# Attention scores in a fused attention and MLP kernel: 64x32 matmuls, one for each head, in place of 128x64 matmuls of two heads

### What is the reference?

```python
# x: (8, 8, 512, 64), state: (8, 8, 32, 64)
scores = scale * np.matmul(x, state.transpose(0, 1, 3, 2))
...
a = softmax(scores); xread = np.matmul(a, state)
scores2 = scale * np.matmul(state, x.transpose(0, 1, 3, 2))
...
a2 = softmax(scores2); sread = np.matmul(a2, x)
attn_out = np.concatenate([xread, sread], axis=2)
# the 8 batches' 544 rows each, 512 columns:
x = ((x @ w1) * (x @ w2) @ w3) @ w_out          # d_ff 1024
h = x @ w_in                                     # d_ff 2048
return (h * relu6(h + 3) / 6) @ w_out2
```

### Which lines change?

Each head has a matmul of its own over its own 64 partitions (row half `h % 2`) and 32 columns, so the zeros of `stT` are no longer multiplied. A head's result goes to the 32 output partitions `row_of(g, h)`: its own number in group 0, and in group 1 the number with its lowest bit flipped. The eight heads of a batch thus use the eight pairs of a row half and a column quarter once each. The pieces that are multiplied with these rows later are stored in the same order, and the copy of the second read takes its columns by the same order. In the batches that a loop computes (4 to 7) one 128x128 transpose of `ident` into `att` stands ahead of the scores.

```diff
+        def row_of(g, h):
+            return h ^ g
...
-                dst = sw_dram[2 * cc:2 * cc + 2, h % 4, BG * gb:BG * (gb + 1), :, h // 4, :]
+                dst = sw_dram[2 * cc:2 * cc + 2, row_of(h // 4, h % 4), BG * gb:BG * (gb + 1), :, h // 4, :]
...
                         last = dve.tensor_copy(dst[rows, 2 * g:2 * g + 2, u, :],
-                                               own[rows, :, h2 * NS:(h2 + 1) * NS])
+                                               own[rows, :, row_of(g, h2) * NS:(row_of(g, h2) + 1) * NS])
...
                 pe.wait_ge(scores_in, 5 * DMA * (u + 1))
+                if not isinstance(u, int):
+                    pe.transpose(att[:, 0, 0:P], ident[:, :], ident[:, :])
                 xs = x_one if isinstance(u, int) and u == 1 else xT
                 for g in range(G):
-                    for pair in range(2):
-                        rows = slice(pair * D, (pair + 1) * D)
-                        k = 2 * g + pair
-                        last = pe.matmul(att[rows, g, :], stT[:, k, rows], xs[:, k, :],
-                                         start=True, stop=True)
+                    for h in range(4):
+                        rows = slice(h % 2 * D, (h % 2 + 1) * D)
+                        cols = slice(h * NS, (h + 1) * NS)
+                        own = row_of(g, h)
+                        k = 2 * g + h // 2
+                        last = pe.matmul(att[own * NS:(own + 1) * NS, g, :], stT[rows, k, cols],
+                                         xs[rows, k, :], start=True, stop=True)
                     last.then_inc(filled[g], 1)
```

### What does the profiler show before the change?

One profiled execution on the slowest core, in us unless ns is written; L12 is line 12 of the kernel. 1 busy time (PEld: TensorE's weight loads), 2 busy tenths in 40 slices (PEclk: granted clock), 3 DMA queues, 4 the chain that ended last, 5 costly groups with the idle time before them and its releaser, 6 DMA issues.

```text
span 1218.3 us, 18948 instructions
## 1 busy us (share of the span) xinstructions
PE 1206.1 (99%) x7052; PEld 1042.1 (86%) x7052; DVE 750.4 (62%) x1058; ACT 547.7 (45%) x854; POOL 220.8 (18%) x327
## 2 busy tenths in 40 slices
PE   8999999999999999999999999999999999999998
PEld 5667777788878788898899988999889998889997
DVE  4666555465858665375678645787456983567632
ACT  6754435332432422235645455554555544555432
POOL 0000000026868788670000000000000000000000
PEclk9999999999999999999999999999999999999999
DMA  9965353538777755748686776867767677776697
GB/s 306 342 210 180 126 165 121 160 131 260 243 247 251 266 205 207 281 147 264 191 258 183 217 229 193 258 184 217 225 196 236 206 217 225 192 209 186 193 307 298
DMA packets 159539, 265.95 MB, mean 218 GB/s; under 512 B 20960, under 2 KB 47584, under 8 KB 157408
## 3 DMA queue, kind: packets, MB, share of 16 engines
q1 hardware_dynamic: 141312, 247.53, 64.6%
q10 hardware_dynamic: 18144, 17.31, 4.1%
HBM read 196.61 MB, written 68.16 MB: 217 GB/s over the span
## 4 chain that ended last, share of the span: by engine, by line
PE 95%; DVE 2%; DMA 1%; issue 1%; ACT 1%; ACTq 0%; DVEq 0%
PE acc L1498 26%; PE acc L1374 15%; PE ab L1386 14%; PE ab L1480 14%; PE att L1480 11%; PE acc L1359 3%; PE att L1316 2%; PE ab L1531 2%; PE acc L1547 2%; PE att L1286 1%; PE att L1269 1%; PE att L1306 1%; PE ab L1269 1%; PE ab L1396 1%; PE att L1323 1%
## 5 line engine op out<-in xcount | busy, mean ns | idle before, releaser
L1498 PEld LDWEIGHTS acc<-ring,slot 128*128 128x128 f32 x2688 | 323.2, 192 | 0.3
L1498 PE MATMUL acc<-ring,slot 128*128 128x256 f32 x2688 | 323.3, 283 | 0.0
L1374 PE MATMUL acc<-mid,wb 128*128 128x512 f32 (+1 forms) x864 | 198.8, 379 | 0.2 <-DVE mid L1099 0.2
L1152 DVE SCALAR_TENSOR_TENSOR slot<-keep,slot 128x1024 fp32r<-128x1024 f32 x112 | 137.3, 1226 | 99.6 <-ACT slot L869 99.6
L1386 PE MATMUL ab<-at,sw 128*128 128x512 f32 x768 | 191.5, 396 | 1.3 <-ACT stage_a L781 1.3
L1480 PE MATMUL ab<-xc,ring 128*128 128x512 f32 x768 | 190.5, 389 | 0.1
L869 ACT ACTIVATE slot<-keep 128x1024 fp32r<-128x1024 f32 x112 | 118.8, 1061 | 145.2 <-PE acc L1498 145.1
L1374 PEld LDWEIGHTS acc<-mid,wb 128*128 128x128 f32 x864 | 155.2, 188 | 31.9 <-issue 1.8
L1386 PEld LDWEIGHTS ab<-at,sw 128*128 128x128 f32 x768 | 141.2, 188 | 38.9 <-issue 7.8
L1480 PEld LDWEIGHTS ab<-xc,ring 128*128 128x128 f32 x768 | 143.8, 188 | 30.0 <-ACT x2a L882 0.3
L1480 PE MATMUL att<-xc,ring 128*128 128x512 f32 x576 | 146.1, 389 | 0.0
(11 more groups left out here) (124 smaller groups left out, 1287.1 us busy)
## 6 DMA issues: line engine op xcount, KB each, us to landing
ring<-combos SPq DMA_DIRECT2D x512, 256.0 KB, 2.9
combos<-comb_out SPq DMA_DIRECT2D x64, 512.0 KB, 3.2
raw<-sw_scratch SPq DMA_DIRECT2D x232, 64.0 KB, 2.1
sw_scratch<-stage_a ACTq DMA_DIRECT2D x39, 256.0 KB, 4.2
xR<-in_x SPq DMA_DIRECT2D x8, 1024.0 KB, 6.7
x_scratch<-ystage SPq DMA_DIRECT2D x8, 1024.0 KB, 5.1
xT<-in_x_t SPq DMA_DIRECT2D x7, 1024.0 KB, 7.5
sw_scratch<-stage_b ACTq DMA_DIRECT2D x25, 256.0 KB, 3.9
```

The lines of the kernel that those rows point to most:

```text
L1152: dve.scalar_tensor_tensor(here[:, :, 1, :], g[:, 2 * j:2 * j + 2], 1.0 / 6.0, here[:, :, 0, :].bitcast(F32), ALU.mult, ALU.subtract).then ...
L1374: last = pe.matmul(acc[:, o, 0:cols], w, r, start=m == 0 and i == 0, stop=m == MA - 1 and i == 2)
L1498: last = pe.matmul(dst, w, r, start=fresh and k == 0 and o % 2 == 0 and nth == 0, stop=k == MA - 1 and nth == 2, skip_group_check=True)
```

### How fast was the old version?

| | |
|---|---|
| time, median of 3 runs (lowest to highest) | 1222.13 us (1221.2 to 1223.01) |
| profiled execution, its own time | 1220.08 us |
| its span in the trace | 1218.3 us |
| TensorE matmul (PE) busy | 1206.1 us (99% of the span) |
| TensorE weight load (PEld) busy | 1042.1 us (86%) |
| VectorE (DVE) busy | 750.4 us (62%) |
| ScalarE (ACT) busy | 547.7 us (45%) |
| GpSimd (POOL) busy | 220.8 us (18%) |
| chain that ended last | PE 95%, DVE 2%, DMA 1%, issue 1%, ACT 1% |
| granted TensorE clock, mean | 0.999 of full speed |

### Did it help?

Run time stayed within half a per cent, down by 0.38%.

The changed kernel takes 1216.24 us (median of 9 executions, 1214.24 to 1220.33) against 1221.2 us for the kernel before (9 executions, 1220.77 to 1223.01, measured beside it). The ratio, taken over all executions, is 0.9962, with a 95% interval of 0.9948 to 0.9977: 4.6 us less, between 2.8 and 6.4 (the two medians lie 5.0 us apart). Measured once more on another occasion it was 1216.07 against 1221.04 us, ratio 0.9964, interval 0.9952 to 0.9976. The prediction was 1217.6 us, 4.5 us under the 1222.13 us that stood as the time before.

The account below looks back on a forecast made before the run. TensorE was taken to bound the kernel at the scores: 0.7 us less in each of eight batches gives 5.6 us, against 0.6 to 0.8 us for transposes, net about 4.5 us. Forecast 1217.6 us, range 1214.8 to 1223.8.

Parts of the forecast that it names:

- Two records in turn, 0.86 us, and 0.3 us for the drain and the starts.: Scores' burst: eight array parts side by side, 2 x 0.43 us plus an estimated 0.3, so 1.15 us in place of 1.86.
- the allowance: Scores' burst: 0.3 us added, by the author's estimate, for the drain and for starting sixteen records.
- the first, which the prediction feared hidden: First batch's burst, near 19 us: its share of the 5.6 us from eight batches may be hidden by start-up.
- The reading that the sum starts from: Scores' burst before the change: eight records in four slots of about 0.43 us, two at once on the column halves.
- If the reading of x limits the burst, it stays at 1.7 to 1.9 us.: Scores' burst: x is read for four column quarters at once; if that limits, only the transposes are left, 1223 us.
- The second feared case: Scores' burst: only two records run at once, 3.4 us, 1.7 us more per batch, about 1236 us; any slower result had 0.14.
- Four extra transposes, 0.6 to 0.8 us together.: Cost of the four added transposes: 0.1 us each, 0.2 us with a switch of the array's form.
- a switch of the array's form: At each added transpose: brings its cost from 0.1 us to 0.2 us.
- What the burst gives back goes to the end of the span nearly whole.: Whole kernel: the scores' saving reaches the end nearly whole, since other engines are busy 63% of the time or less.

### Why was the prediction right, and what it missed?

**Main cause.** The kernel is 4.6 us faster (ratio 0.9962, 0.9948 to 0.9977) because the scores' burst of each batch fell from 1.87 to 1.02 us on an engine that has next to no idle time there (none from 180 to 420 us). Sixteen matmul records run as two rounds of eight (starts at 350.8 and, 0.45 us later, at 351.3), where eight records ran as four rounds of two (74.4, 74.9, 75.3 and 75.7). The trace has two records for each of these float32 matmuls: 112 for the 56 of seven batches now, 56 for 28 before. As many records ran at once as the program gives them separate parts (a row half or all rows, and a column quarter or half): two on the two column halves before, four on four column quarters, four on the four parts without the swap, eight on the eight. That the number of parts is what counts is shown by two kernels: the same 64x32 matmuls without the swap of pairs, so that both groups of heads share four parts, took 1.85 us a burst and 1220.87 us (before: 1220.89); 128x32 matmuls in four column quarters took 1.85 us and 1221.35 us. Leaving out the multiplied zeros brings nothing by itself.

**"Two records in turn, 0.86 us, and 0.3 us for the drain and the starts."** The rounds were as predicted (the second eight start 0.45 us behind the first); the allowance was twice too large. The burst took 1.02 us to the next line, so 0.16 us beyond the rounds, as much as the eight large records had (1.87 less 4 x 0.43 = 0.15). No run shows the 0.3 us, which was the author's estimate. Starting sixteen records costs next to nothing: eight start within 0.05 us, 47 ns from the first to the last, so 7 ns for each further one. All eight bursts are alike; the first, which the prediction feared hidden, was short too. The reading that the sum starts from holds: in the kernel before two records ran at once, in four slots (0.43 us each behind the first).

**"If the reading of x limits the burst, it stays at 1.7 to 1.9 us."** It did not happen: four records over each row half ran at once, in 0.61 us each, and the burst fell from 1.87 to 1.02 us. The second feared case, only two records at a time (1236 us), didn't come either.

**"Four extra transposes, 0.6 to 0.8 us together."** Somewhat too large. A transpose starts 0.20 us ahead of its burst, but the matmuls in front hand over earlier than without it, so that it adds 0.12 us, 0.5 us together. No run shows the 0.1 us that the prediction adds to each for a switch of the array's form: in the kernel before, without a transpose, the twelve matmuls in front of a burst already take 2.82 us (404.23 to 407.05) and 2.72 in front of each other (401.51 to 404.23); with the transpose they take 2.73 to its start. Eight bursts shorter by 0.85 us less these 0.5 give 6.3 us where the prediction had 4.5.

**"What the burst gives back goes to the end of the span nearly whole."** This is the step that failed in part. The reason given for it was that the other engines are busy 63% of the time or less; that is an average over 180 to 420 us, and the wait came at 541 us from a queue of transfers. Up to the second MLP the profiled long execution was 5.98 us ahead of the kernel before (a profiled short one 4.57, with a later start-up). Then, in some executions, it waits. The second MLP reads weight pages that the transfer queue loads only behind GpSimd's last stores (538.98, with the stores' stretch ending at 538.93). In the kernel before the first of these pages landed 0.4 us before it was used. Now GpSimd's work ended 2.7 us earlier and TensorE's need for the page came 5.7 us earlier: TensorE idled for 2.42 us, and the twelve matmuls behind the wait, most of them at half of full clock (0.50 from 544 to 546 us), took 4.42 us in place of 2.72. The lead there fell from 5.98 to 1.45 us. Of what is left, 1.2 us went in one further wait, at 1181 us, where TensorE idled 1.43 us in place of 0.23, and 0.35 us came back behind it, so that the spans differ by 0.6 us. That wait isn't tied to the lead: the kernel without the swap of pairs, which had none, waited 1.17 us there.

**Why the number was right all the same.** In part by luck. The five short executions, 1214.2 to 1216.2 us, are 5.0 to 7.0 us faster than the 1221.2 us before, so the bursts gave more than the 4.5 us predicted; the four long ones, 1218.4 to 1220.3 us, are 0.9 to 2.8 us faster. The measured 4.6 us comes from the mix of both, and the prediction knew of neither.

**How well that is shown.** With the kernel before and GpSimd's last unit made 7.5 us longer, the same idle time (4.75 us) and the same half clock appear, and the kernel takes 1226.12 us in place of 1221.04. With that unit cut short, the changed kernel has no such wait and takes 1214.03 us, all five executions at 1215.4 us or less. A second profile of the unaltered changed kernel, of an execution of 1215.33 us, has no wait, and GpSimd ended 5.9 us earlier in it. So the wait is real and its mechanism is shown; that it is what separates each of the long executions (up to 1220.3 us) from the short ones (from 1214.2 us) is inferred from two profiled ones. The mean clock recorded for each execution fits in the first measurement, 0.998 in the four long ones and 0.999 or 1.0 in the five short ones; in the second the longest (1219.39 us) and the shortest (1214.56 us) both have 0.999, so it decides nothing there. The same cut in the kernel before gave about 1.0 us (ratio 0.9992, 0.9982 to 1.0001) without any such wait in either profile, so not all that the cut brings is the wait: 0.8 us of it lie between the first and third product of the second MLP, where VectorE's step is twice as long (0.84 against 0.42 us) while GpSimd works. Between the two kernels with the cut, where GpSimd ends early in both, the new scores are worth 5.7 us (1214.03 against 1219.7).

**What sets GpSimd's end is open.** In the long execution GpSimd waited 11.86 us for a store that shares the transfers with two 1 MB loads and four pages; in the short one 9.89 us, and it had started that wait 3.2 us earlier. The rest of its 5.9 us, 0.7 us, lies in the work behind the wait. Counted in stretches of 5 us from the first of these loads, the core moved 331, 333 and 395 GB/s in the long execution and 334, 413 and 375 GB/s in the short one. The end varies without the new scores too: 541.16 us in the kernel before, 538.5 us in the kernel without the swap of pairs, whose TensorE is no earlier. Why was not settled.

### What carries over to other kernels?

In these runs small matmuls ran side by side on TensorE only where each had its own pair of row strip and column strip (a burst of 1.02 us on eight such parts, 1.85 on four): count how many records fall on the fullest part, and choose the output partitions (here by one swapped bit) so that consecutive groups fall on different parts. Here, halving the matmuls without that was worth nothing. And where the bounding engine is sped up in one stage, look at the next stage's first loads: they may be queued behind a slower engine's last work. Read from the trace of before when the first of them lands and when it is used; here 0.4 us lay between the two, and any greater lead could turn into a wait. The wait can cost more than its own length (here 2.4 us idle and 1.7 us at half clock).

### What did the runs show of the hardware?

- Eight matmuls of 64x32 on disjoint parts start together and run side by side at the length of one: eight records start at 350.8 us within 47 ns, four over each row half, and last 0.61 us each (64x512), where the records of the kernel before, two at once, last 0.59 to 0.64. The burst takes 1.02 us. Since no more than one record for each part ran at a time (four at once on four parts without the swap), these eight are one of each head. So group 0's four heads, two of each row half, write `att[:, 0, :]` at the same time, on different output partitions. No run here has records that run at once share output partitions.
- In the profile of the changed kernel an idle stretch of TensorE of 2.4 us was followed by half clock for about 3.4 us (granted clock 0.53 from 543 to 544 us, 0.50 to 546, 0.52 to 546.5 and 1.00 behind it), for a loss of 1.7 us beside the 2.4. With one of 4.75 us (GpSimd's end made later) the granted clock was 0.59 in its last 2 us and 0.50 from 553 to 558 us.
- The same subtraction of 128x256 values took VectorE 0.84 us while GpSimd was at work (at 540.60, kernel before) and 0.42 us when it had ended (at 538.04, with the cut).
- The fifth page, of 256 KB, landed 4.0 to 4.2 us after its issue in five profiles and 3.4 us in that of the column quarters; in all six it was issued within 0.1 us of the end of the stores' stretch of the queue. In the two where GpSimd's last operations were cut short, it was issued 3.3 and 4.0 us behind that end, and landed after 2.7 and 2.6 us.
